# GpSimd computes the remainders in the attention stage, reciprocals and one exponential move in program order

### Which function is being tuned?

```python
# attention: 32 heads (4 x 8), 576 tokens, head width 64
scores = scale * np.matmul(q, k.transpose(0, 1, 3, 2))
decay = cum[:, :, :, None] - cum[:, :, None, :]        # cum = cumsum(log f)
scores = np.where(causal, -1e9, scores + decay)
attn = np.exp(scores - np.max(scores, axis=-1, keepdims=True))
attn = attn / (np.sum(attn, axis=-1, keepdims=True) + 1e-09)
x = np.matmul(attn, v)                                  # becomes 2304 x 512
# first feed-forward (512 -> 1536 -> 512), then the second (512 -> 2048 -> 512)
x = (sigmoid(x @ w_gate) * (x @ w_val)) @ w_out
h = x @ w_in
out = np.where(h > 0, h, np.exp(np.minimum(h, 0)) - 1) @ w2_out
```

### What was edited?

Six edits: GpSimd takes the remainders of the twelve w_val blocks and of the first four w_gate/w_out blocks, each right after it has rounded the block; the blocks of w_val are dealt with in other steps, of which 13 and 15 have two; GpSimd takes the twelve remainders of x, between the mask of tile 3 and the scaling; the mask of tile 2 goes from before the scaling into it; VectorE makes sums and reciprocals of head s-1 before the maximum of tile 4 of head s; ScalarE makes the exponential of tile 2 before it rounds the turned tile 4.

```diff
-        CUT_STEP = {4 + j: [j] for j in range(U1)}
+        CUT_STEP = {4: [0], 5: [1], 7: [2], 9: [3], 12: [4], 13: [5, 6], 14: [7], 15: [8, 9], 16: [10], 17: [11]}
...
+            def part_lo(c):
+
+                pool.wait_ge(s_whi, c + 1)
+                nc.gpsimd.tensor_tensor(part_slot(c)[:, 1], stage[:, c % 4], part_slot(c)[:, 0].bitcast(F32),
+                                        ALU.subtract).then_inc(s_wlo, 1)
+
+            def x_lo(visit, kk):
+
+                p = NK * visit + kk
+                w = tile_of(visit)[1]
+                hi_part, lo_part = halves_of(visit)
+                pool.wait_ge(s_xhi, p + 1)
+                nc.gpsimd.tensor_tensor(lo_part[:, kk, 0:w], xp[:, p % 2, 0, 0:w], hi_part[:, kk, 0:w].bitcast(F32),
+                                        ALU.subtract).then_inc(s_xlo, 1)
...
                 for c in CUT_STEP.get(s, []):
                     part_hi(c)
+                    part_lo(c)
...
                 hide(s, 3)
-                hide(s, 2)
+                if s in X_STEP:
+                    x_lo(*X_STEP[s])
                 scale(s - 1, 0)
                 scale(s - 1, 1)
                 scale(s - 1, 2)
+                hide(s, 2)
                 scale(s - 1, 3)
                 scale(s - 1, 4)
...
                 q_hi(s + 1)
+                exps(s, 2)
                 pt_hi(s - 1, 4)
-                exps(s, 2)
                 exps(s, 1)
...
             for s in STEPS:
+                total(s - 1)
                 maxima(s, 4)
-                total(s - 1)
-                for c in CUT_STEP.get(s - 1, []):
-                    part_lo(c)
-                if s in X_STEP:
-                    cut_x(*X_STEP[s])
                 maxima(s, 3)
```

### What did one profiled run look like?

The page is one execution under the profiler, slowest core; times in us unless marked ns, Lnnn a source line. Parts: engine busy times, 40 slices in busy tenths (PEclk is TensorE's granted clock), DMA queues, the critical chain, the costliest instruction groups (busy, mean ns, idle before and its releaser), DMA issues.

```text
span 1080.8 us, 16584 instructions
## 1 busy us (share of the span) xinstructions
PE 1055.4 (98%) x5718; PEld 928.9 (86%) x5718; DVE 579.5 (54%) x1192; ACT 530.1 (49%) x1174; POOL 399.2 (37%) x615
## 2 busy tenths in 40 slices
PE   7999999999999999999999999998998999999998
PEld 6988888888887878888899888998998988888887
DVE  6788777777653643323232244777778764332323
ACT  5777787787772222222222133667666662222222
POOL 4789888777751511000010134544354331000000
PEclk9999999999999999999999999999999999999999
DMA  5777789778743634223130301342333464434423
GB/s 124 180 211 214 159 227 225 198 213 210 201 124 123 211 88 146 69 79 96 49 98 2 117 20 40 98 170 94 132 132 108 148 222 147 137 105 128 136 79 117
DMA packets 148195, 145.36 MB, mean 134 GB/s; under 512 B 66640, under 2 KB 102992, under 8 KB 148112
## 3 DMA queue, kind: packets, MB, share of 16 engines
q1 hardware_dynamic: 147056, 144.04, 46.3%
q10 hardware_dynamic: 1056, 0.26, 0.1%
HBM read 97.00 MB, written 47.26 MB: 133 GB/s over the span
## 4 chain that ended last, share of the span: by engine, by line
PE 82%; DVE 6%; POOL 4%; ACT 3%; issue 2%; DMA 2%; SPq 1%; ACTq 0%; DVEq 0%; POOLq 0%
PE ps L1581 18%; PE ps L1441 16%; PE ps L1443 16%; PE ps L1442 16%; PE ps L1436 4%; PE ps L1417 4%; PE ps L1401 2%; PE ps L1402 2%; DVE wgo L1138 2%; PE ps L1379 2%; PE ps L1454 1%; POOL probs L734 1%; DMA stage<-in_moe_w_out_dram 1%; DVE late_acts L1243 1%; DVE wv L1138 1%
## 5 line engine op out<-in xcount | busy, mean ns | idle before, releaser
L1581 PE MATMUL ps<-wgo,hid 128*128 128x512 f32 x594 | 140.8, 393 | 1.9 <-DVE hid L1138 1.9
L1581 PEld LDWEIGHTS ps<-wgo,hid 128*128 128x128 f32 x594 | 112.5, 190 | 26.0 <-issue 2.2
L1138 DVE TENSOR_TENSOR hid<-xp,hid 128x512 fp32r<-128x512 f32 (+2 forms) x81 | 51.7, 638 | 126.1 <-ACT hid L1036 126.0
L1441 PE MATMUL ps<-acts,wgo 128*128 128x512 f32 (+2 forms) x306 | 110.6, 361 | 4.2 <-DVE late_vbuf L1138 4.2
L1036 ACT CAST hid<-xp 128x512 fp32r<-128x512 f32 (+1 forms) x80 | 46.1, 578 | 137.2 <-PE ps L1581 136.6
L1442 PE MATMUL ps<-acts,wgo 128*128 128x512 f32 (+2 forms) x306 | 110.4, 361 | 0.0
L1443 PE MATMUL ps<-acts,wgo 128*128 128x512 f32 (+2 forms) x306 | 110.3, 361 | 0.0
L1178 DVE CUSTOM_DVE_ANT_0 probs<-ps,decay 128x576 f32<-128x576 f32 (+4 forms) x160 | 74.7, 486 | 59.2 <-PE ps L1402 57.0
L1076 ACT ACTIVATE sig<-ps 128x512 f32<-128x512 f32 (+1 forms) x60 | 33.3, 555 | 142.5 <-PE ps L1443 142.5
L1441 PE MATMUL ps<-acts,wv 128*128 128x512 f32 (+2 forms) x262 | 102.3, 391 | 0.0
L773 POOL TENSOR_TENSOR xp<-xp 128x512 f32<-128x512 f32 (+1 forms) x28 | 35.7, 1276 | 167.2 <-DMA xp<-x_scratch 166.3
(11 more groups left out here) (199 smaller groups left out, 2440.1 us busy)
## 6 DMA issues: line engine op xcount, KB each, us to landing
hidden_scratch<-late_acts SPq DMA_DIRECT2D x96, 192.0 KB, 1.9
decay<-cum_scratch SPq DMA_DIRECT2D x62, 288.0 KB, 4.7
xp<-hidden_scratch SPq DMA_DIRECT2D x64, 256.0 KB, 2.7
xp<-x_scratch SPq DMA_DIRECT2D x48, 256.0 KB, 4.2
x_scratch<-xo SPq DMA_DIRECT2D x64, 144.0 KB, 3.0
val_scratch<-gval SPq DMA_DIRECT2D x36, 256.0 KB, 2.8
vbuf<-val_scratch SPq DMA_DIRECT2D x36, 256.0 KB, 2.7
stage<-in_moe_w_out_dram SPq DMA_DIRECT2D x28, 256.0 KB, 3.8
```

The source lines that it names most:

```text
L1138: return nc.vector.tensor_tensor(dst, src, hi_part.bitcast(F32), ALU.subtract)
L1441: nc.tensor.matmul(o, w(0), x(0), start=start, stop=False)
L1581: last = nc.tensor.matmul(o, hid[:, n % 2, a, m * P:(m + 1) * P], out2_w(u)[:, lo, :], start=u == 0 and a + lo == 0, stop=u == U2 - 1 and ...
```

### How long did it take before?

| | before |
|---|---|
| timed runs, median | 1079.05 us |
| profiled execution's own time | 1082.57 us |
| its span in the profile | 1080.8 us |
| TensorE matmul busy | 1055.4 us (98%) |
| VectorE busy | 579.5 us (54%) |
| ScalarE busy | 530.1 us (49%) |
| GpSimd busy | 399.2 us (37%) |
| GpSimd busy tenths, 40 slices | 4789888777751511000010134544354331000000 |
| VectorE busy tenths, 40 slices | 6788777777653643323232244777778764332323 |

### What happened to the run time?

Change in run time: +1.6%.

The changed kernel took 1096.48 us (median of 4 runs, 1095.47 to 1097.99) against 1079.37 us for the kernel before on the same chips: a ratio of 1.0158, with a 95% interval from 1.0140 to 1.0175. That is about 17 us more. The profiled execution took 1097.99 us with a span of 1096.2 us.

A forecast was written before the change was run, and what follows sets the result against it. TensorE bounds the attention from step 11; earlier, GpSimd sits on the pace-setting loop. Losses of 6.5 + 3.8 less 2.5 us relief give 7.8 us; less 1 us for slack, 1086 us, range 1080.5 to 1091.

The forecast's parts named there:

- where it would hurt: On GpSimd, each block's remainder stands ahead of the copy of k, each one of x ahead of the scaling.
- the price of the subtraction: On GpSimd, a 128x512 subtraction should cost what its addition costs, 1.28 us, beside 0.63 us for the rounding.
- a block behind a step with x: After steps 6, 8, 11, 16, 18 and 19: loop about 11.0 us against 9.8 to 10.1, near 1.1 us each, 6.5 us.
- step 13, two blocks: In step 13 of the attention, two blocks cost about 1 us.
- step 15, two blocks behind x: In step 15 of the attention, two blocks behind x cost about 2.8 us.
- VectorE's relief: Gives back about 0.4 us per early step without x before them, 0.2 in later x steps, some 2.5 us in all.
- the 1 us of slack: Taken off the summed loss of 7.8 us for slack that the prediction could not see.
- the loop in steps without x: Scaling starts some 1.3 us sooner; a step with one block needs about 9.1 us of GpSimd's loop, no loss against 9.9.
- the scaling behind x: After an x step scaling starts about where it did; with a block in the next step the loop is about 11.0 us.
- The way to the other side: GpSimd's idle time absorbs most subtractions, 0.3 to 0.5 us stalls leave the first twelve steps: about 1075 us; faster: chance 0.10.

### Why was the prediction right in direction and wrong in size?

The prediction said slower, 1086 us with 1080.5 to 1091 as range, and the kernel took 1096.48 us. The expected loss was 6.8 us, the measured one 17.

**The main cause.** The change puts a subtraction of 1.3 us for each of sixteen weight blocks on GpSimd, ahead of the copy of k for which TensorE's next scores wait. TensorE's waits for that copy grew from 0.9 to 15.2 us. With these remainders alone back on VectorE the kernel took 1.0002 times the time of the kernel before; with the same instructions left on GpSimd but behind the copy of k, 1.0019 times; with nothing else changed but these remainders moved to GpSimd, 1.0102 times. In the profiled execution about 3 us more went with the clock of TensorE, which fell to half for some 7 us behind the longest of these waits.

**Right: where it would hurt, and the price of the subtraction.** The prediction put each block's remainder on the loop through the copy of k and gave it the time of GpSimd's addition of the same shape, 1.28 us; it measured 1.28 to 1.29 us.

The prediction's sum against the same intervals of the two traces, from the copy of k of step 3 to that of step 22:

| term | predicted, us | measured, us |
|---|---|---|
| a block behind a step with x (after steps 6, 8, 11, 16, 18, 19) | 6.5 | 9.1 |
| step 13, two blocks | 1.0 | 2.5 |
| step 15, two blocks behind x | 2.8 | 3.0 |
| from step 15 to 16, one block, half the clock for some 7 us | 0 | 4.0 |
| the other ten intervals, with VectorE's relief (and the 1 us of slack) | -3.5 | -1.7 |
| sum | 6.8 | 16.9 |

**Wrong: the loop in steps without x.** The first step that failed is "a step with one block then needs about 9.1 us of that loop: no loss against 9.9". The loop was closed over the reciprocal, which the change does make sooner. But there is a second path from one copy of k to the next: over the scores and the maxima of tiles 3 and 2 to the masks of tiles 1 and 0, which reuse the decay buffers. From the copy of k at 124.04 it was 5.6 us to those masks, with 1.13 us of waiting, and then 6.5 us to the next copy: the sooner reciprocals cannot shorten this path, and GpSimd stood still while it ran. One block measured 9.9 to 10.1 us (10.9 in the first such step) and not 9.1, two measured 12.1 where about 11 was reckoned.

**Wrong: the scaling behind x.** The second step that failed is that "after an x step the scaling starts about where it did, since the remainder of x takes the time won", with 11.0 us for the loop. In steps 6, 8 and 11 there was next to no time to be won: GpSimd's addition of x had already filled the wait for the maximum of tile 4, of which 0.2 to 0.3 us was left. The remainder of x came on top, so the scaling began 4.0 us after the copy of k (4.6 in steps 6 and 8, where GpSimd also waited 0.7 to 0.9 us for ScalarE's rounding of x) in place of 3.1 to 3.2. The loop measured 11.5 us, and 12.0 behind steps 6 and 8. The six costs were 2.2, 2.3, 1.8, 1.1, 1.2 and 0.7 us: the last three fit the forecast of 1.1 by luck, as their loop was 10.4 to 10.9 us before and not the 9.8 to 10.1 that the prediction took.

**Left out: the clock.** Step 15 lost 2.9 us as TensorE ran at 1.2 GHz for some 7 us behind its idle time; the other 1.1 us of its 4.0 is the block. The prediction reckoned its stall at the full clock.

**Wrong: what the relief gives back.** The prediction counted 2.5 us of relief on VectorE and took 1 us more off for slack. Four intervals without x and without a block did get shorter, by 1.2 to 1.4 us each, of which in three of them 0.6 us is a rounding that now stands in another step, but the steps with one block beside them got longer, and the early steps from 3 to 11 took 2.9 us more in sum. Over all ten intervals 1.7 us came back.

**The way to the other side** (GpSimd's idle time absorbs the subtractions, about 1075 us) did not come about. The idle time was there in the steps without x, but the wait for the masks came before the blocks in program order, so it could not be used by them; in the steps with x hardly any was left. Behind the copy of k the work did fit, with GpSimd busy for 38.10 of 40 us, and even so the kernel was not faster than before.

**What was not seen at all: the new orders are no gift.** Alone they made the kernel before 1.0097 times as long, since with the reciprocals ahead GpSimd starts its scaling before VectorE's remainders, and these then take 2938 ns in place of 867. In the changed kernel VectorE has none of these remainders left to be held up, so the two losses do not add up. With the orders and the blocks on GpSimd but the x remainders on VectorE the kernel took 1.0143 times the time of before, much like the changed kernel's 1.0158: moving the x remainders neither helped nor hurt. With the orders, the x remainders on GpSimd and the blocks' remainders on VectorE in the same step it was 1.0002; there the remainders of the w_val blocks on VectorE took 1748 ns on the mean (0.82 us in steps 7 and 9, 2.75 in step 12), so they were held up in part of the steps only. Which of the x remainders and the new steps spared the others was not isolated.

### What carries over to other kernels?

Before work is put on an engine with idle time, find every wait between which it will stand, and close each loop that runs through that engine: the idle time helps only if it lies behind the new work in program order. A copy that another engine waits for belongs ahead of work that nobody waits for: here the same instructions in the other order were worth 15 us. And an earlier result that lets one engine start sooner can take a shared resource from another; look at the mean ns of an unchanged operation after any change of order.

### What did the runs show of the hardware?

- An elementwise subtraction of 128x512 from SBUF to SBUF on VectorE took 867 ns on the mean where it could start before GpSimd's scaling, and 2938 ns where GpSimd was ahead. It waited through five GpSimd instructions that followed each other without a gap and ended 0.53 us after the last. VectorE's subtractions that read PSUM did not change: 128x384 of the turned tiles took 554 and 548 ns in the same two kernels. The hold-up is booked as busy time of VectorE.
- Small operations are held up too: the sum of 128x5 took 169 ns on the mean before, 285 ns in the changed kernel and 471 ns with the blocks behind the copy of k. In the changed kernel one of them took 0.94 us, from 147.38 to 148.32, and ended just behind GpSimd's addition of x (147.00 to 148.29).
- Behind 3.48 us without a weight load TensorE was granted half its clock for some 7 us; behind 2.30 us, in step 13 of the same run, it kept 1.00. The length of the gap alone does not decide: with the blocks in their old steps the clock was 0.50 from 100 to 103 us behind a gap of only 2.12 us that had ended at 98.22, and with the x remainders back on VectorE it fell behind gaps of 2.31 and 2.56 us. What does decide, these runs do not show.
